# A fused attention, expert and projection kernel: rows of block 1 by SyncE's queue, high-half products first, weight loads ahead of waits for q, fewer splits among the scatters

### What is the reference?

```python
k_p = k.reshape(B, H, Sp, 8, D).mean(axis=3)       # B 4, H 8, S 576, D 64, Sp 72
v_p = v.reshape(B, H, Sp, 8, D).mean(axis=3)
attn = softmax(scale * q @ k_p.T) @ v_p            # x: 2304 rows of 512
noisy = x @ w_gate + log1p(exp(x @ w_noise)) * noise
top2, top2_w = two largest of 8 experts, softmax over the two
out[token] += top2_w * (relu(x @ w1[e]) @ w2[e])   # w1[e] 512x1024, w2[e] 1024x512
h = out @ w_in                                     # 512x2048
result = maximum(0.01 * h, h) @ w_out              # 2048x512
```

### What does the change do?

- **SyncE's list.** Weight loads are placed ahead of waits for q (chunk 11 before q 13 instead of q 16, for one); the nine writes of zero rows are spread in small groups over the list; the rows of block 1 are loaded by SyncE (`load_second_rows`) once the lists, the landing of turn 1 and the regrouping of block 0's rows are there. The landings of turns 0 and 1 are now told by GpSimd; for block 3 ScalarE waits for the last turn's landing itself.
- **GpSimd.** 14 chunks instead of 12 are split before the first scatter; scatters then go in groups of 4, 4, 4, then 5, 5, then 8, then 6, with one split between groups.
- **Block 0's rows** are regrouped, turned and copied in two halves of the contraction, in two PSUM banks, with a semaphore for each half. VectorE makes the low half in one instruction as before.
- **TensorE.** For blocks 0 to 4 (up 0 to 5, down 0 to 4, with up 5 in the new form as well) the products with the high half of the rows or of h come first, and the wait for the low half stands behind them. The number of products is the same.

The diff, cut to its core:

```diff
@@ -362,6 +365,23 @@
                 c = n if n < CHUNKS else second_chunk(n - CHUNKS)
                 sp.dma_start(w_raw[:, n % RING, :], wall[n // CHUNKS, :, c * CHUNK:(c + 1) * CHUNK]
                              ).then_inc(w_in[n % RING], 16)
+
+            def load_second_rows():
+
+                sp.wait_ge(lists_ready, 1)
+                sp.wait_ge(first_known, 2)
+                sp.wait_ge(x_regrouped, 2)
+                row = sp.value_load(block_row[0:1, 1:2], min_val=0, max_val=DUMMY)
+                needed = sp.value_load(first_needs[0:1, 1:2], min_val=1, max_val=2)
+                sp.wait_ge(early_landed, needed)
+                for a in range(QUADS):
+                    sp.dma_start(xs[a * QUAD:(a + 1) * QUAD, :].rearrange("i (t c) -> i t c", t=QUADS),
+                                 x_sorted[bass.ds(row, P), a * P:(a + 1) * P].rearrange("(t i) c -> i t c", t=QUADS)
+                                 ).then_inc(xs_in, 16)
+
+            def zero_rows_of(first, end):
+                for row in ZEROED[first:end]:
+                    sp.dma_start(x_sorted[row:row + P, :], zero_rows[:, :]).then_inc(x_zeroed, 16)
 
             load_k(0)
             load_k(1)
...
@@ -396,60 +416,61 @@
             load_q(7)
             load_k(10)
             load_w(3)
+            load_w(4)
             load_q(8)
             load_k(11)
             load_v(8)
-            load_w(4)
+            load_w(5)
+            load_w(6)
             load_q(9)
             load_v(9)
             load_v(10)
-            load_w(5)
+            load_w(7)
+            sp.wait_ge(zeros_made, 1)
+            zero_rows_of(0, 1)
             load_q(10)
             load_v(11)
             load_k(12)
-            load_w(6)
+            load_w(8)
+            load_w(9)
             load_q(11)
             load_k(13)
...
+            load_q(14)
+            load_v(14)
+            load_w(13)
+            zero_rows_of(6, 8)
+            load_q(15)
+            load_v(15)
+            load_w(14)
+            zero_rows_of(8, 9)
             sp.dma_start(y_blocks[0:P, :], zero_rows[:, :]).then_inc(y_zeroed, 16)
-            load_k(15)
-            load_v(12)
-            load_w(8)
-            load_q(13)
-            load_v(13)
-            load_v(14)
-            load_w(9)
-            load_q(14)
-            load_v(15)
-            load_w(10)
-            load_q(15)
-            load_w(11)
+            load_w(15)
             load_q(16)
             load_q(17)
-            for n in range(12, CHUNKS + 4):
+            for n in range(CHUNKS, CHUNKS + 4):
                 load_w(n)
 
-            sp.wait_ge(x_sent_first, 16 * FIRST_SENT)
-            sp.sem_inc(first_landed, 1)
             load_w(CHUNKS + 4)
             load_w(CHUNKS + 5)
-            sp.wait_ge(x_sent_early, 16 * EARLY_SENT)
-            sp.sem_inc(early_landed, 1)
-            load_w(CHUNKS + 6)
+            load_second_rows()
             sp.wait_ge(x_sent_mid, 16 * MID_SENT)
             sp.sem_inc(mid_landed, 1)
-            load_w(CHUNKS + 7)
-            load_w(CHUNKS + 8)
+            load_w(CHUNKS + 6)
             sp.wait_ge(x_sent_late, 16 * LATE_SENT)
-            sp.sem_inc(first_landed, 1)
-            sp.sem_inc(early_landed, 1)
             sp.sem_inc(mid_landed, 1)
-            for n in range(CHUNKS + 9, 2 * CHUNKS):
+            for n in range(CHUNKS + 7, 2 * CHUNKS):
                 load_w(n)
             with sp.Fori(2, STAGES) as s:
                 for c in range(CHUNKS):
...
@@ -565,41 +586,35 @@
                 for u in POOL_V.get(n, ()):
                     pool_v(u)
             rows = rows_of(0)
-            for n in range(SPLIT_FIRST, CHUNKS):
-                at = (n - SPLIT_FIRST) * 3
-                send_rows(0, rows[at:at + 3])
-                split_chunk(n)
+            send_rows(0, rows[0:4])
+            split_chunk(14)
+            send_rows(0, rows[4:8])
+            split_chunk(15)
+            send_rows(0, rows[8:12])
             rows = rows_of(1)
-            send_rows(1, rows[0:3])
+            send_rows(1, rows[0:5])
             pool.wait_ge(x_sent_first, 16 * FIRST_SENT)
+            pool.sem_inc(first_landed, 1)
             split_next(1, 0, second_chunk(0), 2 * STAGE)
-            send_rows(1, rows[3:6])
+            send_rows(1, rows[5:10])
             split_next(1, 1, second_chunk(1), 2 * STAGE)
-            send_rows(1, rows[6:10])
-            rows = rows_of(2)
-            send_rows(2, rows[0:3])
+            pool.wait_ge(x_sent_early, 16 * EARLY_SENT)
+            pool.sem_inc(early_landed, 1)
+            send_rows(2, rows_of(2))
             split_next(1, 2, second_chunk(2), 2 * STAGE)
-            send_rows(2, rows[3:6])
-            split_next(1, 3, second_chunk(3), 2 * STAGE)
-            send_rows(2, rows[6:8])
-            rows = rows_of(3)
-            send_rows(3, rows[0:1])
-            pool.wait_ge(x_sent_early, 16 * EARLY_SENT)
-            split_next(1, 4, second_chunk(4), 2 * STAGE)
-            send_rows(3, rows[1:4])
-            split_next(1, 5, second_chunk(5), 2 * STAGE)
-            send_rows(3, rows[4:6])
+            send_rows(3, rows_of(3))
 
             def await_last_use(s):
 
                 end = pool.value_load(block_end[0:1, bass.ds(s - 2, 1)], min_val=1, max_val=BLOCKS)
                 pool.wait_ge(blocks_done, end)
 
-            for c in range(6, CHUNKS):
-                if c == 9:
+            for c in range(3, CHUNKS):
+                if c == 6:
                     pool.wait_ge(x_sent_mid, 16 * MID_SENT)
-                if c == 13:
                     pool.wait_ge(x_sent_late, 16 * LATE_SENT)
+                    pool.sem_inc(first_landed, 1)
+                    pool.sem_inc(early_landed, 1)
                 split_next(1, c, second_chunk(c), 2 * STAGE)
             pool.wait_ge(lists_ready, 1)
             with pool.Fori(1, EXPERTS // 2) as j:
...
@@ -751,14 +766,56 @@
                 pe.matmul(out_ap, lhs_hi, rhs_lo, start=False, stop=False)
                 return pe.matmul(out_ap, lhs_lo, rhs_hi, start=False, stop=last)
 
-            def up(b, expert, turned=True):
+            def up_high_first(b, expert):
+
+                base = expert % 2 * (2 * STAGE)
+                pe.wait_ge(split, expert * CHUNKS + CHUNKS)
+                if b == 0:
+                    pe.wait_ge(half_hi_made, 1)
+                else:
+                    pe.wait_ge(xs_hi_made, b + 1)
+                for n in range(F // BANK):
+                    to = ps[:, H_BANK + n, :]
+                    hi, lo = ([bass.ds(base + (part * STAGE + k * F + n * BANK), BANK) for k in range(KD)]
+                              for part in range(2))
+                    for k in range(KD):
+                        if b == 0 and n == 0 and k == KD // 2:
+                            pe.wait_ge(xs_hi_made, 1)
+                        pe.matmul(to, xs_hi[:, k, :], w_split[:, hi[k]], start=k == 0, stop=False)
+                        pe.matmul(to, xs_hi[:, k, :], w_split[:, lo[k]], start=False, stop=False)
+                    if n == 0:
+                        pe.wait_ge(xs_split, b + 1)
+                    for k in range(KD):
+                        mm = pe.matmul(to, xs_lo[:, k, :], w_split[:, hi[k]], start=False, stop=k == KD - 1)
+                    mm.then_inc(h_summed, 1)
+
+            def down_high_first(b, expert):
+
+                base = expert % 2 * (2 * STAGE)
+                if b > 0:
+                    pe.wait_ge(y_copied, b)
+                to = ps[:, Y_BANK, :]
+                for half in range(2):
+                    ks = range(half * KF // 2, (half + 1) * KF // 2)
+                    hi, lo = ({k: bass.ds(base + (part * STAGE + W2 + k * D), D) for k in ks} for part in range(2))
+                    pe.wait_ge(hT_hi_made, b * 2 + half + 1)
+                    for k in ks:
+                        pe.matmul(to, hT_hi[:, k, :], w_split[:, hi[k]], start=k == 0, stop=False)
+                        pe.matmul(to, hT_hi[:, k, :], w_split[:, lo[k]], start=False, stop=False)
+                    pe.wait_ge(hT_split, b * 2 + half + 1)
+                    for k in ks:
+                        mm = pe.matmul(to, hT_lo[:, k, :], w_split[:, hi[k]], start=False, stop=k == KF - 1)
+                    if half == 0:
+                        mm.then_inc(half_down, 1)
+                mm.then_inc(blocks_done, 1)
...
@@ -811,10 +872,10 @@
                                    start=False, stop=True, skip_group_check=True)
                 mm.then_inc(x2_turned, 1)
 
-            def down(b, expert, first, last=False, with_turn=False):
+            def down(b, expert, last=False, with_turn=False):
 
                 base = expert % 2 * (2 * STAGE)
-                if not first and not last:
+                if not last:
                     pe.wait_ge(y_copied, b)
                 for k in range(KF):
                     if last and k == KF // 2:
...
@@ -1097,18 +1158,21 @@
```

(28 more changed lines are left out.)

55 lines of the change are left out of this document (34 added, 21 removed).

### Where does the old version spend its time?

How to read it: one execution, slowest core, us unless ns; L and a number is a source line. 1 busy time by engine, 2 the same in 40 slices (tenths; PEclk the granted TensorE clock), 3 DMA queues, 4 the chain that set the end, 5 groups by cost and what they waited for, 6 DMA issues and landing times.

```text
span 1001.4 us, 16570 instructions
## 1 busy us (share of the span) xinstructions
PE 973.0 (97%) x4703; PEld 818.0 (82%) x4704; DVE 700.3 (70%) x1445; ACT 252.3 (25%) x466; POOL 398.8 (40%) x455
## 2 busy tenths in 40 slices
PE   5999889999999999999999999999999999999998
PEld 4989667888888888888888888888888888888886
DVE  5787625899999999999999945456636646662222
ACT  3543112211211121121121113222222222222222
POOL 5758883563819092836547069301000101000000
PEclk9998899999999999999999999999999999999999
DMA  8875554352626263534536145211010101001001
GB/s 306 277 245 209 200 190 116 97 176 73 178 67 182 65 172 101 138 120 116 150 94 175 45 116 148 64 43 43 22 63 22 43 1 63 22 1 43 0 1 43
DMA packets 72362, 105.84 MB, mean 106 GB/s; under 512 B 9472, under 2 KB 31616, under 8 KB 72320
## 3 DMA queue, kind: packets, MB, share of 16 engines
q1 hardware_dynamic: 35456, 63.59, 21.2%
q10 hardware_dynamic: 31104, 22.82, 7.1%
q0 software_dynamic: 5760, 18.88, 5.7%
HBM read 77.21 MB, written 28.05 MB: 105 GB/s over the span
## 4 chain that ended last, share of the span: by engine, by line
PE 87%; POOL 7%; DMA 2%; issue 2%; SPq 1%; DVE 1%; ACT 0%; POOLq 0%; DVEq 0%
PE ps L750 27%; PE ps L752 27%; PE ps L751 27%; POOL x_sorted L526 3%; PE ps L672 1%; POOL w_split L561 1%; PE ps L699 1%; POOL w_split L503 1%; DMA w_raw<-in_wall_dram 1%; SPq L418 1%; POOL w_split L559 1%; PE ps L682 1%; DMA k_raw<-in_kT_dram 1%; DMA x_sorted<-x_rows,slots_i 1%; POOL w_split L501 0%
## 5 line engine op out<-in xcount | busy, mean ns | idle before, releaser
L1412 DVE STREAM_TRANSPOSE ps<-ps 32x256 f32<-32x256 f32 x592 | 275.8, 466 | 13.4
L561 POOL TENSOR_TENSOR w_split<-w_raw,w_split 128x512 fp32r<-128x512 f32 x144 | 187.4, 1302 | 12.0
L559 POOL TENSOR_SCALAR w_split<-w_raw 128x512 fp32r<-128x512 f32 x144 | 91.3, 634 | 166.9 <-PE ps L752 165.3
L1621 DVE TENSOR_TENSOR g_sb<-h_small,ps 128x512 f32<-128x512 f32 (+1 forms) x80 | 50.8, 634 | 134.5 <-ACT h_small L1185 134.2
L750 PE MATMUL ps<-w_split,xs_hi 128*128 (+1 forms) x344 | 135.0, 393 | 6.4 <-DVE xs_lo L1400 5.3
L750 PE MATMUL ps<-w_split,hT_hi 128*128 (+1 forms) x344 | 134.3, 390 | 1.2 <-DVE hT_lo L1430 1.2
L751 PE MATMUL ps<-w_split,xs_hi 128*128 (+1 forms) x344 | 134.6, 391 | 0.0
L752 PE MATMUL ps<-w_split,xs_lo 128*128 (+1 forms) x344 | 134.5, 391 | 0.0
L751 PE MATMUL ps<-w_split,hT_hi 128*128 (+1 forms) x344 | 133.9, 389 | 0.0
L752 PE MATMUL ps<-w_split,hT_lo 128*128 (+1 forms) x344 | 133.8, 389 | 0.0
L619 POOL DMA_INDIRECT y_in<-y_blocks,y_rows x36 | 34.6, 961 | 238.4 <-DVE x L1564 194.0
(11 more groups left out here) (197 smaller groups left out, 1425.8 us busy)
## 6 DMA issues: line engine op xcount, KB each, us to landing
w_raw<-in_wall_dram SPq DMA_DIRECT2D x160, 256.0 KB, 2.8
xs<-x_sorted ACTq DMA_DIRECT2D x172, 64.0 KB, 2.4
y_blocks<-y_sb ACTq DMA_DIRECT2D x43, 256.0 KB, 2.1
k_raw<-in_kT_dram SPq DMA_DIRECT2D x16, 288.0 KB, 4.8
q_sb<-in_qT_dram SPq DMA_DIRECT2D x18, 256.0 KB, 4.9
v_raw<-in_vT_dram SPq DMA_DIRECT2D x16, 288.0 KB, 5.4
out_dram<-h_sb SPq DMA_DIRECT2D x10, 256.0 KB, 2.0
x_sorted<-zero_rows SPq DMA_DIRECT2D x9, 256.0 KB, 3.6
```

Source lines behind the costliest of these rows:

```text
L559: pool.tensor_scalar(hi, w_raw[:, a, :], 1.0, 0.0, ALU.mult, ALU.add).then_inc(split_hi, 1)
L561: pool.tensor_tensor(lo, w_raw[:, a, :], hi.bitcast(F32), ALU.subtract).then_inc(split, 1)
L1412: ins = dve.transpose(ps[a * QUAD:(a + 1) * QUAD, HT_BANK:HT_BANK + 2, :] .rearrange("p n (k t i) -> p (n k) t i", t=QUADS, i=QUAD)[:, :, ...
L1621: dve.tensor_tensor(g_sb[:, f % 2, 0:n], h_small[:, f % 2, 0:n], ps[:, H2_BANK + f % 2, 0:n], ALU.max).then_inc(g_made, 1)
```

### What were the times without the change?

| | us |
|---|---|
| median of 3 runs | 1002.19 (1001.68 to 1005.34) |
| the profiled execution | 1003.08 |
| its span | 1001.4 |

### What was predicted before the run?

Bound: the start of TensorE's unbroken run at up 3. Gains of 1.4 (block 0's rows), 0.7 and 0.3 (down 0), 1.0 (up 1), 2.8 (up 2), 1.9 (clock), 1.1 (up 3): 1002.2 - 9.2 = 993.0 us, range 990.5 to 998.0.

### Did it help?

Faster: a run takes 1.2% less time than it did.

The changed kernel took 991.49 us (median of 4 runs, 990.37 to 993.13) against 1002.42 for the kernel before beside it: a ratio of 0.9884, with a 95% interval of 0.9868 to 0.9900. That is 10.9 us faster, where 9.2 had been forecast, and inside the stated range of 990.5 to 998.0. The profiled execution took 992.35 us for a span of 990.8.

A forecast was written before the change was run, and what follows sets the result against it.

The forecast's parts named there:

- What bounds the kernel: TensorE runs unbroken from up 3 at 151.47 us; an earlier start moves the end one for one.
- Part 1: GpSimd scatters: first at 66.5, last at 126.9 instead of 137.17, after removing an 8.77 us wait for a weight chunk.
- slack of 2 us: Block 3's rows ready at 140.2, up 3 at 142.3; later scatters cost one for one beyond 2 us.
- Part 2: Block 0's rows by halves: up 0 at 109.3 instead of 110.67, a gain of 1.4 us.
- Part 3: Block 1's rows loaded by SyncE from 116.4: up 1 at 123.0 instead of 126.43, 3.4 us gained by there.
- Part 4: Up 2 at 130.5 instead of 136.75, pause 2.84 down to 0.3, no half clock expected; up 3 at 142.3.
- The forecast's own sign: Turn of block 0's rows still at 108.3 to 108.6; prediction wrong if it comes later than 109.
- (a): More weight transfers pace attention: up to 4.5 us paid, 997.5; chance 0.12, shared with a clock falling where it did not.
- (b): Scatters do not move as told: 996.2 with half the move lost, 1002 with all; chance 0.12 together.
- (c): GpSimd's work at 49.4 to 58.1 slows VectorE's routing of turn 0: 14 us lost, 1007; chance 0.04.

The follow-up runs named there:

- groups of three: Changed kernel with the scatters of turns 1 to 3 in groups of three, three more splits before the last scatter: 0.9902, 993.62 us.
- filled: Changed kernel with old product order plus unread products, five before up 0 and four before down 0: 0.9918, 995.18 us.
- new lists alone: Kernel before with only SyncE's list (without load_second_rows) and GpSimd's order of the changed kernel: 0.9939, 996.46 us.

### Why was the prediction right, and where not?

The steps side by side, in us; the last column takes 1.9 off the forecast, by which attention ended earlier in this trace:

| | forecast | measured | forecast less 1.9 |
|---|---|---|---|
| first scatter | 66.5 | 67.87 | |
| last scatter | 126.9 | 124.14 | 125.0 |
| turn of block 0's rows | 108.5 | 106.60 | 106.6 |
| up 0 | 109.3 | 107.58 | 107.4 |
| SyncE's load | 116.4 | 115.91 | 114.5 |
| up 1 | 123.0 | 121.00 | 121.1 |
| up 2 | 130.5 | 128.56 | 128.6 |
| up 3 | 142.3 | 140.36 | 140.4 |

- **What bounds the kernel** held: up 3 moved by 11.1 us and the span by 10.6. The run behind up 3 took 0.5 us more than before (850.4 against 849.9; in the second trace 1.0 more); where is open.
- **Part 1, scatters**, held in mechanism and size. The first scatter was 1.4 us later than forecast, so that GpSimd came to turn 1 with some 0.3 us to spare instead of 1.7 (idle for 0.57 us, where 0.30 stands between any two scatters), and the last scatter was 0.9 us before the corrected forecast. This part is needed for all others: without it 1.4 us remain. The slack of 2 us at block 3's rows was 4.1 in the trace, and groups of three bore it out: 4.3 of 5.6 us hidden.
- **Part 2, block 0**: the gain of 1.4 before up 0 came out as 1.2 (up 0 stands 0.98 behind the turn of rows instead of 2.14). The forecast puts it under the halves and doesn't divide it. The experiment with whole rows gives the halves 0.44, and the old product order gives the order 1.01 (up 0 at 1.99 behind the turn).
- **Part 3, block 1 by SyncE**: its time came true, but its reason held only in small part, and its own terms were off. SyncE issued 1.9 us behind the lists, where 0.7 had been taken and 1.5 was the upper end; from first issue to VectorE's turn passed 3.42 us, where 4.94 had been taken. The two errors nearly cancel, and that was luck. The part put the 3.1 us between lists and load down to ScalarE's queue. With the high halves first ScalarE has made its copy by 115.3 and could issue just as soon; going back to ScalarE costs 0.7 us at up 1 and 0.5 at up 3. Measured from the turn of rows, up 1 came from 17.90 us (108.53 to 126.43) down to 14.40 (106.60 to 121.00). With the new order and ScalarE's load it is 15.09, with the old order, filled, and SyncE's load 16.27 (106.70 to 122.97). So the 3.4 by up 1 are real (3.5), the order brings the larger share, and each of the two edits covers part of what the other would bring. The prediction costed the move on the kernel before, not on the kernel with the new order.
- **Part 4** was right that up 2 keeps the full clock, but its reason, that none follows the pauses of 0.98 and less, holds for its rows alone. A pause of 0.97 was followed by one (old product order, at 117.3, and new lists alone, at 116.6). In the trace of the old product order the half clock was the largest item, 3.0 of 5.1 us. The first trace of the kernel before has only the stretch near 138, so the 3.0 are no part of the 11.1 us between the first traces; the forecast had 1.9 for that stretch, booked under up 2.
- **The missing 1.5 us** of the median are not in any of these terms. The likeliest account is that attention ended earlier in most executions of the changed kernel than in the trace from which the forecast counted. The traces show that the changed kernel passes on when attention ends (103.8 to 108.7, above) and that the first trace of before had one of the late ends; for the executions without a trace it is not shown. The forecast's own sign, a turn of rows at 108.3 to 108.6, failed in the first trace (106.60). Taken from the profiled 1003.08, the forecast less 1.9 gives 992.0, and the profiled execution took 992.35. In the kernel before this could not be seen in the time, as the scatters held up 3 at 151.3 to 151.5 either way.
- **Rivals.** (a), attention paced by transfers, did not happen: DMA is at 1.01 of its engines in 44 to 60 us, TensorE's busy time there is unchanged. (b) did not happen: the scatters moved. (c) did not happen either: VectorE's 14.39 us in that stretch are those of the earlier trace rows. The Trainium skill's rule on the shared port pair (SBUF — State Buffer, "Who interferes with whom") would allow a loss there; this trace shows none for the operations of that stretch.

### What carries over to other kernels?

Cost an edit on the kernel as the other edits leave it: here two edits at the same wait each covered part of what the other brings (15.09 and 16.27 us to up 1 with one of them, 14.40 with both), while two groups worth 6.1 and 1.4 us alone gave 11.6 together, because each had been hidden behind the other's bound. Products that need only what is ready, put ahead of the wait, pay twice on TensorE: for the wait, and for the half clock that can follow it. When a bound is taken away, look at what varied behind it before; it now reaches the end.

### What did the runs show of the hardware?

- A pause of TensorE of 1 to 1.5 us in a stretch of dense products was followed in some traces by some 3 us at a granted clock of 0.50 (the 1.2 GHz level), and in others not. It was in the old product order (1.35 us before 107.20, 0.97 before 117.29), with the new lists alone (1.48 before 106.51, 0.97 before 116.58) and in the second trace of the kernel before (1.50 before 108.85). It was not in the first trace of that kernel (1.48 before 110.67, 0.98 before 119.17 and before 126.43). With products nobody reads in the two pauses of the old order the clock stayed at 1.00 in the one trace taken.
- Near the end of attention the clock fell in every trace, at 92 to 103 us, for 7 to 14 us, and the place differed between executions of the same kernel (92.7 and 99.3; 99.0 and 101.5). Idle products in the pause ahead of it did not prevent it: with them it fell at 103.4 in one trace and at 97.3 in the other.
- Near 68 to 70 us the clock was at 0.50 for 3.4 us in five traces and for 7 us in one, and stayed at 1.00 in eight; kernels with the same attention are among both. Sixteen score products took 3.19 us in such a stretch and 1.74 without.
